# Moving two first taps and three conv steps from the attention loop to behind its last tile

### What does this kernel compute?

```python
a = softmax(q @ k.T * scale + bias)          # keys: the last 96, and the first 8; ALiBi slopes
x = heads_together(a @ v)                    # B x S x 512
gate = sigmoid(sum_k conv_w[k] * x[s + k - 4])       # 5 taps, causal, per channel
x = (gate * (x @ w_val)) @ w_out             # 512 -> 512
h = relu(x @ w_in)                           # 512 -> 1024
gate = sigmoid(sum_k conv2_w[k] * h[s + k - 1])      # 3 taps, centred
out = (h * gate) @ w2_out                    # 1024 -> 512
```

### What was edited?

The table of early steps is empty, so all eight steps of blocks 0 and 1 stand behind the copies of the last tile on VectorE, ahead of `take_x(TILES - 1)`. On ScalarE the two taps, with the three waits that the first one needed, stand behind the last tile's two copies; the taps of blocks 2 and 3 follow them at once, as before.

```diff
-EARLY_STEPS = {t: 1 for t in range(TAPS_FROM + 3, TILES - 1)}
+EARLY_STEPS = {}
...
                     exp_of(t + 1, 3)
                     for i in range(HH, H):
                         exp_of(t + 1, i)
-                    if t == TAPS_FROM:
-                        act.wait_ge(cw_in, 32)
-                        act.wait_ge(x_edges, 1)
-                        act.wait_ge(x_ready, N // P)
-                    if TAPS_FROM <= t < TAPS_FROM + 2:
-                        first_tap_of(0, t - TAPS_FROM)
                 copy_t0(TILES - 1, 0)
                 copy_t0(TILES - 1, 2)
+                act.wait_ge(cw_in, 32)
+                act.wait_ge(x_edges, 1)
+                act.wait_ge(x_ready, N // P)
+                first_tap_of(0, 0)
+                first_tap_of(0, 1)
```

### What does the profiler show before the change?

How to read it: one execution, slowest core, us unless ns; L and a number is a source line. 1 busy time by engine, 2 the same in 40 slices (tenths; PEclk the granted TensorE clock), 3 DMA queues, 4 the chain that set the end, 5 groups by cost and what they waited for, 6 DMA issues and landing times.

```text
span 259.1 us, 4771 instructions
## 1 busy us (share of the span) xinstructions
PE 248.1 (96%) x1702; PEld 199.7 (77%) x1702; DVE 183.4 (71%) x469; ACT 147.8 (57%) x346; POOL 46.8 (18%) x71
## 2 busy tenths in 40 slices
PE   8999989989789899999999999999999999999995
PEld 7644558888688778888888888888888888888883
DVE  0388369998989988989805969986139989990000
ACT  1061649999999854455517058855458559662100
POOL 1002255777478612000000000000000000000000
PEclk9999999999999999999999999999999999999999
DMA  6799957897976120000000000000000004004021
GB/s 204 266 341 270 287 199 202 248 239 229 271 220 202 57 74 4 0 4 0 0 0 3 0 0 0 1 3 0 0 0 3 0 0 162 3 0 162 0 115 47
DMA packets 24636, 24.69 MB, mean 95 GB/s; under 512 B 3732, under 2 KB 16532, under 8 KB 24484
## 3 DMA queue, kind: packets, MB, share of 16 engines
q1 hardware_dynamic: 23460, 23.37, 29.8%
q10 hardware_dynamic: 1152, 1.01, 1.2%
HBM read 21.03 MB, written 3.34 MB: 94 GB/s over the span
## 4 chain that ended last, share of the span: by engine, by line
PE 84%; ACT 9%; DVE 5%; issue 2%
PE ps L592 21%; PE ps L594 21%; PE ps L593 21%; PE ps L478 9%; ACT prob L732 6%; PE ps L559 3%; DVE prob L982 3%; PE ps L525 2%; PE ps L563 2%; ACT probT L739 2%; PE ps L493 2%; PE ps L489 1%; DVE probT L989 1%; DVE xT L1005 1%; ACT Wh L720 0%
## 5 line engine op out<-in xcount | busy, mean ns | idle before, releaser
L732 ACT ACTIVATE prob<-prob,low 128x232 f32<-128x232 f32 (+1 forms) x96 | 44.2, 465 | 4.9 <-DVE low L982 4.8
L1010 DVE SCALAR_TENSOR_TENSOR g<-xT,cw,g 128x512 f32<-128x512 f32 x48 | 34.7, 787 | 1.6 <-ACT g L767 1.6
L838 ACT ACTIVATE h<-ps 128x512 f32<-128x512 f32 x24 | 14.0, 596 | 31.2 <-PE ps L594 31.1
L982 DVE CUSTOM_DVE_ANT_0 prob<-ps,bias 128x232 f32<-128x232 f32 x80 | 28.0, 388 | 1.5 <-PE ps L525 1.5
L559 PE MATMUL ps<-probT,v_new 128*64 128x128 f32 x192 | 19.3, 280 | 6.5 <-ACT probT L739 6.5
L592 PE MATMUL ps<-gh,Wh 128*128 128x512 f32 x64 | 24.9, 389 | 0.0
L593 PE MATMUL ps<-gl,Wh 128*128 128x512 f32 x64 | 24.9, 389 | 0.0
L594 PE MATMUL ps<-gh,Wl 128*128 128x512 f32 x64 | 24.9, 389 | 0.0
L592 PE MATMUL ps<-hghA,w2h 128*128 128x512 f32 x64 | 24.9, 389 | 0.0
L593 PE MATMUL ps<-hglA,w2h 128*128 128x512 f32 x64 | 24.9, 389 | 0.0
L594 PE MATMUL ps<-hghA,w2l 128*128 128x512 f32 x64 | 24.9, 389 | 0.0
(11 more groups left out here) (110 smaller groups left out, 590.1 us busy)
## 6 DMA issues: line engine op xcount, KB each, us to landing
q_rows<-in_q SPq DMA_DIRECT2D x12, 256.0 KB, 4.3
kW<-in_k SPq DMA_DIRECT2D x12, 256.0 KB, 5.4
v_new<-in_v SPq DMA_DIRECT2D x12, 240.0 KB
invT<-inv_turned SPq DMA_DIRECT2D x20, 128.0 KB, 3.4
out<-xT SPq DMA_DIRECT2D x5, 512.0 KB, 2.8
w<-in_w SPq DMA_DIRECT2D x8, 256.0 KB, 9.3
v_old<-in_v SPq DMA_DIRECT2D x10, 192.0 KB
prob<-in_wval SPq DMA_DIRECT2D x1, 1024.0 KB, 4.9
```

Of the source, the lines that this page charges most:

```text
L732: act.activation(part, part, ACT.Exp, scale=-1.0, bias=low[:, t % 2, i:i + 1], accum_out=total[:, t % 2, i, 0:1]).then_inc(exp_done, 1)
L838: act.activation(h_cols(m, c), pieces(HB(m), c), ACT.Relu).then_inc(relu_done, 1)
L982: dve.tensor_tensor_reduce(prob[:, t % 2, i, cols], SC(f, e)[:, i % HH // 2, cols], table, -SCALE, 3.0e38, ALU.add, ALU.min, low[:, t % 2, ...
L1010: dve.scalar_tensor_tensor(out=pieces(g[:, m, :], c), in0=x_cols(m, c, tap - PAD1), scalar=cw1[:, m, tap:tap + 1], in1=pieces(g[:, m, :], ...
```

### What were the times without the change?

| | before |
|---|---|
| time, median of 3 | 260.68 us |
| profiled execution | 260.86 us, span 259.1 us |
| TensorE (PE) busy | 248.1 us, 96% |
| VectorE (DVE) busy | 183.4 us, 71% |
| ScalarE (ACT) busy | 147.8 us, 57% |
| GpSimd (POOL) busy | 46.8 us, 18% |
| granted TensorE clock | 1.0 |
| TensorE waiting, `probT` copies of ScalarE | 6.5 us in 11 waits |
| TensorE waiting, all else | 1.3 us |

### Faster or slower?

New time over old: 0.9971, so close to no change.

Over 20 runs of each, the kernel took 260.07 us after the change (259.24 to 261.5) and 260.87 before it (260.16 to 262.13): a ratio of 0.9971, 95% interval 0.9959 to 0.9984, or by this ratio 0.75 us faster (0.4 to 1.1). The profiled execution after the change took 259.24 us.

What follows compares the result with a forecast made beforehand. It took a loop of TensorE, VectorE and ScalarE to bound the kernel until about 89 us, then TensorE without a gap; 260.68 - 1.1 + 0.15 gave about 259.7 us, range 258.9 to 260.8.

Steps and rivals of the forecast that it cites:

- its base: The time of the kernel before from which the forecast subtracts its gains and adds its cost: 260.68 us.
- the mechanism: Attention loop until about 89 us: the change gains what it takes out, provided no late operand later makes TensorE wait.
- The second tap costs 0.6 us, the first nothing.: ScalarE in the attention loop: TensorE waited for the second tap's tile copy, the first fell into slack; gain 0.6 us.
- Two of three steps cost 0.26 us each, though each takes 0.75; the third is free.: VectorE in the loop: two steps delay the next scores, the third falls under the value product; gain 0.5 us.
- What is late behind the loop costs 0 to 0.3 us, about 0.15.: Behind the last tile: eight steps, each after its tap, use up the slack of x's first low half; TensorE waits.
- The slip of the first low half of x: VectorE behind the last tile: taking x and this half slip 1.7 us, ending near 103.35; TensorE wants it at 103.44.
- the way to a slower kernel: Late steps collide with GpSimd's scaling; second chunk's value product and first hidden product late, 2.5 us: 262.0 us; slower by over 0.5%: 0.07.

### Why was the prediction right, and the term that was too small?

The main cause: while the attention runs, its loop of TensorE, VectorE and ScalarE sets the pace, and moving side work of the conv out of it (the first taps, multiplies on ScalarE, and three multiply-add steps on VectorE) took 1.05 us out of that loop: 54.89 to 53.84 us from the second QK product to the first value product. Some 0.30 us came back in the tail, from there to the end, where TensorE went into the value product of the second chunk 0.19 us late. 0.75 us remained in the traces, and the timed runs say 0.75 by their ratio (260.87 to 260.07 us, ratio 0.9971, interval 0.9959 to 0.9984). The forecast was 259.7 us, 0.95 us under its base, most likely within 0.5%; the mechanism held, and the gain came 0.2 us smaller. The interval, 0.4 to 1.1 us, has room for both figures, so the single terms are judged by the traces.

- *The second tap costs 0.6 us, the first nothing.* Right. With the second tap gone from the loop its tile took 5.04 us and not 5.62, and TensorE's wait for ScalarE's copy fell from 1.06 to 0.44 us. With the first tap alone back in the loop, the loop stayed at 53.84 us; with both back and no early step, it took 54.41. The tap took 0.71 us, of which the next exp felt 0.61, and that is near the 0.58 of the price. The Trainium skill, "ScalarE: Activation LUTs", section "What ACT_TABLE_LOAD costs", gives for an activation with immediate operands 186 ns + 0.833 ns per element, about 93 ns more for a pointer operand (the tap has one, its scale), and about 93 ns of overlap back to back. An estimate from these figures for 512 elements is 706 ns, and 613 ns to the next start; the trace agrees with 0.71 and 0.61 us.
- *Two of three steps cost 0.26 us each, though each takes 0.75; the third is free.* Right. Measured 0.25 and 0.24. The wait that a step filled was that for the next QK product: without a step 0.99 us lie between the copy that takes x and the next score (77.01 to 78.00), with one 0.59 (79.08 to 79.67). The step put the copy back by 0.67 us (78.41 to 79.08); 0.40 of it went into that slack, and the rest pushed the scores. With the steps alone moved, the loop took 54.41 us, and the same with only the third one kept, 54.42. The third ran while TensorE had the first value product to do, and was free even at the 1.73 us that it took before.
- *What is late behind the loop costs 0 to 0.3 us, about 0.15.* Right in kind, and too small: it was 0.30, the top of what was allowed. The slip of the first low half of x was put at 1.7 us and was 1.82 (it began 11.83 us behind the first value product before and 13.65 after). The gap was 0.19 us, and about 0.1 more went where TensorE started again: its first two starts behind the gap lie 0.30 us apart, the next eight or so 0.224 to 0.236, and those behind them 0.227. The forecast had no term for that. With the low half put ahead of the conv steps, the same kernel had no gap and its tail fell from 170.26 to 169.87 us; it took 259.59 us, which the intervals don't set apart from 260.07.
- *Why it was late.* The forecast laid it to eight steps in place of five and to their taps. That alone would not have done it. One of VectorE's steps took 1.78 us in place of 0.74 as GpSimd scaled x of the last tile; it did so before the change too, when there was slack for it. With the scaling moved behind the conv, the eight steps were as many and as late, the step took 0.74, there was no gap, and the tail took 169.88 us. The forecast carried this meeting over without a term of its own, inside the time of the first low half before the change, and named it only as the way to a slower kernel, late also at the first hidden product, at 262.0 us (its terms add to 262.1). No trace was late there. In the changed kernel the meeting was worth 0.38 us of the tail; where two steps met a scaling, with the steps alone moved, the tail took 170.69 us and 169.95 without the meetings.
- *The meeting as the traces show it.* GpSimd's scaling was issued at 98.68 under a step of 98.52, took 1.73 us and not its usual 1.29, and the step behind it, of 99.18, took 1.78. The times come out if each first waited for the other to end, to within 0.2 us, and then ran its usual time. The Trainium skill, "SBUF — State Buffer", section "Who interferes with whom", says that a VectorE instruction with two SBUF inputs contends with a GpSimd instruction that reads SBUF, that one with at most one SBUF input, outside the 2-port perf modes, does not, and that the order of issue decides who is blocked. The traces agree. With only the third early step kept, that step was issued ahead of a scaling, took 0.75 us and left the scaling 1.48; before, the scaling was first, took 1.29, and the step took 1.73. The copy that takes x, with its one input in PSUM, ran at 88.68 under the former scaling (88.44 to 89.92) and took its usual 0.69 us.

### What carries over to other kernels?

Price a piece of side work by what its engine's next duty on the loop loses, not by its length: here a tap of 0.71 us cost 0.6 us or nothing, and a step of 0.75 us cost 0.25 or nothing, according to the slack in front of the next score, exp or copy. Work pushed behind the loop is free only until the first operand that the next stage wants, so put that operand first; in its trace one reordered instruction kept the 0.3 us that the move gave back. And look at what the third engine does at the new place: three more VectorE steps, or one step stretched from 0.74 to 1.78 us by a GpSimd instruction, opened no gap by themselves, and together they did.

### What did the runs show that was not expected?

Starting the late conv sooner did not end it sooner. With the taps left in the loop, the eight steps started right behind the last copies and took 6.42 us; with their taps in front of them, in the changed kernel, they started just after GpSimd's scaling of tile 10 and took 5.39. In the traces that scaling waits for a DMA, which brings the inverse sums back from memory. It began 3.46 us behind the first value product in the kernel before, 3.88 with only the third step kept, 4.03 in the changed kernel, 4.67 in the same with the low half first, 4.48 with the first tap in the loop and 5.66 with the steps alone moved. This does not go by the taps: both were in the loop at 3.46, 3.88 and 5.66. A step that met it took 0.96 to 1.78 us in place of 0.74. One trace for each kernel can't say how often that happens.

Three of the timed ratios came faster than their traces' stretches add up to: 0.9 us with the steps alone moved, 0.6 with only the third step kept, and 0.5 with the steps moved and the scaling later, against intervals of about 0.6 us either way. All three keep both taps in the loop, and what they gained elsewhere stays open; the start up to the second QK product alone moved between 33.40 and 34.25 us from trace to trace. So the 0.58 us of the second tap is shown by the traces of the loop and not by the times: with the scaling later, the kernel without taps in the loop took 259.43 us and the one with both 259.85, and their intervals overlap.
